# Middle key chunk summed in four quadrants of the array from the values themselves, and the last query tiles reordered

## The diff under test

A matmul of the middle chunk no longer takes all 128 tokens against 130 columns in which GpSimd has set the other batch's rows to zero; it takes 64 tokens, 64 features and 65 columns, so that two matmuls stand where one stood, and the tile vm and its selections are gone. The sums of batch b and head h lie in bank h XOR b, and the second head's middle chunk waits on the first head's. At the end of the queries TensorE takes the first half of the last transposition before the numerators of the last tile but one, and the second half behind them; the last tile's numerators go to projection banks and don't wait for the x ahead of them; VectorE normalises tile 15 before it centres the last half step, and places the third group one step earlier; GpSimd makes that group's rows. ScalarE saves a unit's embedded sums at the latest in step KSTEPS + 1, but for the last unit's.

```diff
@@ -311,6 +308,10 @@
 
             return 2 * BLOCKS * (chunk // BLOCKS) + BLOCKS + chunk % BLOCKS + 1
+
+        def sums_of(t, h):
+
+            return pj[h][:, :, :].rearrange("p a n -> p (a n)") if t == T - 1 else nd[:, h, :]
 
         def fetch(engine, n, part, expert=None):
...
@@ -457,34 +458,15 @@
 
-            def middle(u):
-
-                chunk = u * CH + MID
-                pool.wait_ge(v_in[chunk // THIRD % (VR * THIRDS)], 16 * (u // VR + 1))
-                if u >= VR:
-                    pool.wait_ge(kv_acc, summed_up(chunk - VR * CH))
-                for b in range(2):
-                    values = vs[:, u % VR * CH + MID, :].rearrange("p (h c) -> p h c", h=2)
-                    one = nc.gpsimd.affine_select(out=vm[:, u % VR, :, b, :], in_=values, pattern=[[0, 2], [0, VC]],
-                                                  compare_op=ALU.is_ge, fill=0.0, base=(HALF - 1, -HALF)[b],
-                                                  channel_multiplier=(-1, 1)[b])
-                one.then_inc(vm_set, 1)
-
-            middle(0)
             constants()
-            for m in range(KP + 1):
-                for u in range(1, UNITS):
-                    if m == (u * CH + MID) // BLOCKS - 1:
-                        middle(u)
-                c = m - A_HIGH // 2 - 1
-                if 0 <= c < WC:
-                    weight_low(0, c)
+            for c in range(WC):
+                weight_low(0, c)
             for t in range(T):
                     weight_low(2, t - C_SLOT - 1)
-                for r in range(EARLY):
+                for r in range(LAST):
                     first, end = RANKED[r]
...
@@ -577,22 +559,17 @@
                     if c == 0 and u >= 2:
                         pe.wait_ge(kv_copied, u - 1)
-                    if c == MID:
-                        pe.wait_ge(vm_set, u + 1)
+                    if c == MID and h == 1:
+                        pe.wait_ge(kv_acc, 2 * BLOCKS * m + j + 1)
                     for sg in range(2):
                         features = kp[:, s % FR, sg, j, :]
-                        bank = kv[u % 2][h]
-                        if c == MID:
-                            cols = slice(sg * 2 * VC, (sg + 1) * 2 * VC)
-                            values = vm[:, u % VR, h].rearrange("p b c -> p (b c)")
-                        else:
-                            b = 0 if c < MID else 1
-                            cols = slice((sg * 2 + b) * VC, (sg * 2 + b + 1) * VC)
-                            values = vs[:, u % VR * CH + c, h * VC:(h + 1) * VC]
-                        for rows in SIDES:
-                            last = nc.tensor.matmul(bank[rows, cols], features[:, rows], values,
-                                                    start=c == 0 and sg == 0, stop=c == CH - 1,
-                                                    skip_group_check=True)
+                        values = vs[:, u % VR * CH + c, h * VC:(h + 1) * VC]
+                        for cols_out in SIDES:
+                            for b, tokens in ((0, SIDES[0]), (1, SIDES[1])) if c == MID else ((int(c > MID), slice(0, P)),):
+                                cols = slice((b * 2 + sg) * VC, (b * 2 + sg + 1) * VC)
+                                last = nc.tensor.matmul(kv[u % 2][h ^ b][cols_out, cols], features[tokens, cols_out],
+                                                        values[tokens, :], start=c == 0 and sg == 0, stop=c == CH - 1,
+                                                        skip_group_check=True)
                     last.then_inc(kv_acc, 1)
 
...
@@ -631,7 +608,7 @@
                 if n < 2:
                     pe.wait_ge(kv_copied, UNITS)
-                else:
+                elif t < T - 1:
                     pe.wait_ge(x_set, t)
                 pe.wait_ge(ke_copied, (g + 1) * KD)
...
@@ -639,7 +616,7 @@
                         for b, rows in zip((first_b, second_b), SIDES):
-                            last = nc.tensor.matmul(nd[rows, h, cols], qp[:, n % FR, sg, j, rows],
+                            last = nc.tensor.matmul(sums_of(t, h)[rows, cols], qp[:, n % FR, sg, j, rows],
                                                     kvs[:, g * KD + j, b, sg, h * VE:(h + 1) * VE],
...
@@ -672,7 +649,7 @@
                     for i in range(2):
-                        last = nc.tensor.matmul(pj[1][:, 0, 0:1], rows, til0_b[:, t, i:i + 1], start=t + i == 0,
+                        last = nc.tensor.matmul(qt[0][:, 0, 0:1], rows, til0_b[:, t, i:i + 1], start=t + i == 0,
                                                 stop=t + i == T)
...
@@ -689,7 +666,7 @@
                 for _ in range(count):
-                    nc.tensor.matmul(pj[0][:, 0, :], ones[:, :], ones[:, :], start=True, stop=True)
+                    nc.tensor.matmul(pj[2][:, 0, :], ones[:, :], ones[:, :], start=True, stop=True)
 
...
@@ -700,11 +677,11 @@
                 if m < KP + T:
                     project(m)
-                if m == KP + T:
-                    numerate(2 * (m - 2 - KP))
-                    numerate(2 * (m - 2 - KP) + 1)
                 if KP < m <= KP + T:
                     turn(2 * m - 2)
+                    if m == KP + T:
+                        numerate(2 * (m - 2 - KP))
+                        numerate(2 * (m - 2 - KP) + 1)
                     turn(2 * m - 1)
                 if 1 <= m <= KP:
...
@@ -724,8 +701,7 @@
                         kv_embed(u)
             pe.wait_ge(moved0, LAST)
-            pe.wait_ge(early_rows, RANKED[EARLY][0])
-            pe.wait_ge(rows_set, RANKED[LAST][0] - RANKED[EARLY][0])
+            pe.wait_ge(early_rows, RANKED[LAST][0])
             invert_first(0, RANKED[LAST][0])
             keep_busy(4)
...
@@ -909,10 +885,10 @@
             def save_kv(u):
                 act.wait_ge(kv_acc, summed_up((u + 1) * CH - 1))
-                for h in range(2):
-                    into = kvs[:, u].rearrange("p b s c -> p s b c")[:, :, :, (E, VE)[h]:(E, VE)[h] + VC]
-                    sums = kv[u % 2][h][:, 0:4 * VC].rearrange("p (s b c) -> p s b c", s=2, b=2)
-                    last = nc.scalar.copy(into, sums)
+                for n in range(2):
+                    at, step = ((E, 4 * VE + VE - E), (VE, 4 * VE + E - VE))[n]
+                    into = strided(kvs[:, u, 0, 0, at:at + 1], (step, 2), (2 * VE, 2), (1, VC))
+                    last = nc.scalar.copy(into, kv[u % 2][n][:, 0:4 * VC].rearrange("p (b s c) -> p b s c", b=2, s=2))
                 last.then_inc(kv_copied, 1)
 
...
@@ -954,7 +930,7 @@
                     if s == 2 * (summed(u) + 2):
                         save_turned(u)
-                    if s == 2 * (summed(u) + 3):
+                    if s == (2 * (summed(u) + 3) if u == UNITS - 1 else min(2 * (summed(u) + 3), KSTEPS + 1)):
                         save_embedded(u)
                 t, late = divmod(s - KSTEPS - 5, 2)
...
@@ -1121,7 +1097,7 @@
                     dve.wait_ge(l_set, t - XO + 1)
-                values = nd[:, n, 0:4 * VE].rearrange("p (j c) -> p j c", c=VE)
+                values = sums_of(t, n)[:, 0:4 * VE].rearrange("p (j c) -> p j c", c=VE)
                 x_half = nc.vector.tensor_tensor(xo[:, t % XO, :, n, :], values,
...
@@ -1194,7 +1170,7 @@
                 then(nc.vector.tensor_scalar(posi[:, 1, tt], posi[:, 0, tt], P - 1, None, ALU.bitwise_and))
                 rows_of = nc.vector.tensor_copy(rowf[:, tt], posi[:, 1, tt])
-                if r < EARLY:
+                if r < LAST:
                     rows_of.then_inc(placed, 1)
                 else:
...
@@ -1207,10 +1183,13 @@
                 m, odd = divmod(s, 2)
                 t = m - 2 - KP
+                if s == STEPS - 1:
+                    normalise(t)
                 if s < STEPS:
                     centre(s)
                 if odd and t >= 0:
-                    normalise(t)
+                    if s != STEPS - 1:
+                        normalise(t)
                     dve.wait_ge(x_set, t + 1)
                     logits(t)
...
@@ -1228,11 +1207,9 @@
                     if s == 2 * (KP + end + 1) + 1:
                         route(r)
-                    if s == 2 * min(KP + end + 3, KP + T) + 1:
+                    if s == 2 * min(KP + end + 3, KP + T - 1) + 1:
                         place(r)
                         choose_first(r)
-                        if r == EARLY:
-                            rows(first, end)
             for n in range(2):
                 normalise_last(n)
                 if n == 0:

```

More of the change, by code:

```diff
@@ L70, in program @@
     LAST = len(RANKED) - 1
-    EARLY = LAST - 1
     TA = 8
@@ L154, in program @@
                 vs = a("vs", [P, VR * CH, 2 * VC])
-                vm = a("vm", [P, VR, 2, 2, VC])
                 xo = a("xo", [P, XO, 4, 2, VE])
@@ L270, in program @@
         v_in = [sem(f"v_in{i}") for i in range(VR * THIRDS)]
-        vm_set = sem("vm_set")
         q_in = [sem(f"q_in{i}") for i in range(QR)]
```

(4 more changed lines are left out.)

## The program it belongs to

```python
def phi(x):
    proj = np.einsum('bhsd,df->bhsf', x, w_phi)
    proj = proj - np.max(np.abs(proj), axis=-1, keepdims=True)
    return np.concatenate([np.exp(proj), np.exp(-proj)], axis=-1)
q_p, k_p = (phi(q), phi(k))
kv = np.einsum('bhsf,bhsd->bhfd', k_p, v)
z = np.sum(k_p, axis=2)
num = np.einsum('bhsf,bhfd->bhsd', q_p, kv)
den = np.einsum('bhsf,bhf->bhs', q_p, z)[..., None] + 1e-06
...
expert_idx = np.argmax(logits, axis=1)
```

## Where the time went without the edit

| What | Value |
|---|---|
| median of three runs | 794.53 us |
| the profiled execution's own time, its span | 797.76 us, 796.0 us |
| TensorE matmul busy | 776.5 us (98%) |
| VectorE, ScalarE, GpSimd busy | 353.0, 242.5, 265.5 us |
| chain that ended last | PE 89%, DVE 5%, issue 2% |
| summing of keys, 65 columns (x1024 records) | 36.4 us busy |
| summing of keys, middle chunk, 130 columns (x128 records) | 10.0 us busy |
| selection of the middle values on GpSimd (x16) | 4.5 us busy |
| granted TensorE clock, 150.7 to 153.7, 153.7 to 156.9, 156.9 to 159.1 us | 1.00, 0.68, 0.69 |

### One profiled run, no edit

The page is one execution under the profiler, slowest core; times in us unless marked ns, Lnnn a source line. Parts: engine busy times, 40 slices in busy tenths (PEclk is TensorE's granted clock), DMA queues, the critical chain, the costliest instruction groups (busy, mean ns, idle before and its releaser), DMA issues.

```text
span 796.0 us, 16877 instructions
## 1 busy us (share of the span) xinstructions
PE 776.5 (98%) x6536; PEld 697.4 (88%) x6536; DVE 353.0 (44%) x683; ACT 242.5 (30%) x483; POOL 265.5 (33%) x261
## 2 busy tenths in 40 slices
PE   8999999789999999999999999999999999999996
PEld 7998988778888888888888889989999899999994
DVE  6676899775454354444544552212302223022120
ACT  6787766524221245022232200121111112111111
POOL 2131324337691599355565960010010000100001
PEclk9999999999999999999999999999999999999999
DMA  7754373136743366134334303010011100100001
GB/s 206 245 159 171 94 228 108 56 91 228 254 156 133 119 239 238 60 134 177 128 138 154 137 15 70 25 44 24 27 40 27 40 26 17 49 0 13 28 1 40
DMA packets 51846, 82.41 MB, mean 104 GB/s; under 512 B 6528, under 2 KB 28160, under 8 KB 51008
## 3 DMA queue, kind: packets, MB, share of 16 engines
q1 hardware_dynamic: 37008, 38.56, 15.3%
q10 hardware_dynamic: 10752, 31.56, 11.0%
q0 software_dynamic: 4016, 11.29, 4.3%
HBM read 65.39 MB, written 16.01 MB: 102 GB/s over the span
## 4 chain that ended last, share of the span: by engine, by line
PE 89%; DVE 5%; issue 2%; DMA 1%; ACT 1%; POOLq 0%; POOL 0%; DVEq 0%; SPq 0%; ACTq 0%
PE up L822 9%; PE up L824 9%; PE up L823 9%; PE hp L764 6%; PE yp L791 6%; PE hp L765 6%; PE hp L766 6%; PE yp L789 6%; PE yp L790 6%; PE kv L593 4%; PE pj L567 3%; PE ht L774 3%; PE nd L642 2%; PE op L838 2%; PE op L840 2%
## 5 line engine op out<-in xcount | busy, mean ns | idle before, releaser
L430 POOL TENSOR_TENSOR w<-raw,w 128x512 fp32r<-128x512 f32 x144 | 181.2, 1298 | 151.3 <-ACT w L942 148.8
L942 ACT CAST w<-raw 128x512 fp32r<-128x512 f32 x144 | 80.6, 619 | 187.7 <-DMA raw<-w 161.2
L535 POOL DMA_INDIRECT out<-os_,tag_s x18 | 17.5, 972 | 298.2 <-ACT os_ L1038 256.0
L1404 DVE TENSOR_TENSOR m<-up,m 128x384 f32<-128x384 f32 x36 | 20.1, 557 | 174.4 <-PE up L824 174.4
L822 PE MATMUL up<-yh,w 128*128 128x384 f32 x288 | 96.8, 336 | 0.0
L824 PE MATMUL up<-yh,w 128*128 128x384 f32 x288 | 96.4, 335 | 0.0
L823 PE MATMUL up<-yl,w 128*128 128x384 f32 x288 | 96.3, 334 | 0.0
L764 PE MATMUL hp<-w,xh 128*128 (+1 forms) x200 | 80.8, 404 | 1.3 <-DVE xl L1282 1.3
L1023 ACT COPY m<-up 128x384 f32<-128x384 f32 x36 | 17.4, 482 | 210.6 <-PE up L824 210.6
L789 PE MATMUL yp<-w,hh 128*128 (+1 forms) x200 | 80.5, 402 | 0.0
L765 PE MATMUL hp<-w,xl 128*128 (+1 forms) x200 | 78.6, 393 | 0.0
(11 more groups left out here) (211 smaller groups left out, 1440.8 us busy)
## 6 DMA issues: line engine op xcount, KB each, us to landing
raw<-w ACTq DMA_DIRECT2D x24, 1024.0 KB, 7.0
raw<-w SPq DMA_DIRECT2D x8, 1024.0 KB, 6.4
ys<-yo SPq DMA_DIRECT2D x25, 256.0 KB, 2.9
raw<-wx ACTq DMA_DIRECT2D x6, 1024.0 KB, 6.0
kr<-kx SPq DMA_DIRECT2D x24, 192.0 KB, 4.2
vs<-v SPq DMA_DIRECT2D x24, 192.0 KB, 3.9
qr<-qx SPq DMA_DIRECT2D x18, 256.0 KB, 4.2
xd<-xo SPq DMA_DIRECT2D x18, 256.0 KB, 2.8
```

Of the source, the lines that this page charges most:

```text
L430: nc.gpsimd.tensor_tensor(half(m, LO)[:, cols], fetched(m)[:, cols], half(m, HI)[:, cols], ALU.subtract).then_inc(w_low, 1)
L942: nc.scalar.copy(half(n, HI)[:, cols], fetched(n)[:, cols]).then_inc(w_hi, 1)
```

## On the chip

Change in run time: -0.30%.

| | Kernel before | Changed kernel |
|---|---|---|
| median, measured beside each other | 797.58 us (19 runs, 794.34 to 800.14) | 795.49 us (19 runs, 793.21 to 797.43) |
| ratio, 95% interval | | 0.9970 (0.9957 to 0.9983) |
| profiled span | 796.0 us | 793.8 us |

The change gains 0.3%, about 2.4 us (0.0030 times 797.6; the interval is 1.4 to 3.4 us). The median before that the prediction started from, 794.53 us, came from the first three of these runs, and in all 19 it is 3.05 us higher.

A forecast was written before the change was run, and what follows sets the result against it. TensorE was taken to set the pace in the key stage, and a chain through numerators, VectorE and a gather at the seam to the experts; +0.7 - 0.8 - 3.2 = -3.3 us gave 791.2 us, range 789.6 to 793.2.

The forecast's parts named there:

- the key stage: Middle chunks before the queries: sixteen records of 65 columns at 31.6 ns cost 0.05 us more, sixteen times, +0.7 us.
- The change of stages: From keys to queries: TensorE's 0.94 us wait for an earlier unit's embedded sums mostly goes, -0.8 us.
- The end of the queries: Last query step: TensorE's 3.06 us idle time shrinks as VectorE normalises tile 15 before centring, -3.2 us.
- the placing of tokens hides: Case at the end of the queries: up to -3.9 us instead of -3.2 us.
- VectorE as the limit: End of the queries: VectorE's centring, placing and two normalisations end near 159.2 us, against 162.4 before.
- The rival: Middle chunks: quadrants don't overlap, 68 ns a record, 1.09 instead of 0.46 us each, +10 us, near 801 us; slower given 0.06.

## Afterwards

### Why the prediction was right and wrong

**Outcome.** A gain of 3.3 us was forecast, from 794.5 to 791.2 us, with a range of 789.6 to 793.2; measured were 797.58 us before and 795.49 us after, a ratio of 0.9970, or 2.4 us. The direction was right, and the time lay outside the range. Most of the miss, 3.05 of 4.3 us, is the time from which the sum started: three runs of the kernel before had a median of 794.53 us, nineteen have 797.58. The range left too little room for this, although the profiled execution of the same kernel had taken 797.76 us. The other 1.2 us can't be told from noise, since 3.3 us lies within the measured 1.4 to 3.4 us. In the sum itself the step that failed to the bad side is the key stage, put at +0.7 us where the traces show +1.8.

**Main cause of the outcome.** Two parts of the change gain, the reordered end of the queries and the embedded sums saved earlier, and the third, the middle chunk in quadrants, gives about half back. With the old middle chunk put back and all else changed, the kernel was 5.3 us faster than before (ratio 0.9933, 0.9912 to 0.9955); with the quadrants too it is 2.4 us faster; with the quadrants alone it was 3.9 us slower (ratio 1.0049, 1.0027 to 1.0072).

**The step that failed: the key stage.** The prediction said that sixteen records of 65 columns at 31.6 ns each cost 0.05 us more than eight of 130, +0.7 us in all. From the third projection to the first of the queries the key stage took 62.41, 63.06 and 61.93 us in three kernels with quadrants and 60.28, 60.66, 60.52, 61.43 and 60.31 us in five without, 1.8 us more in the mean (62.47 against 60.64). The difference is made up of longer steps and of halts.

The longer steps: one with a middle chunk measured 2.48 or 2.63 us against 2.44, depending on where the middle chunk lies in it. Seven of the eight steps count, since the first is hidden behind another wait (from the third projection to the fifth both kernels took 6.90 us); in the profiled execution of the changed kernel they add up to 0.8 us (four times 0.19, two times 0.04, and the last as before). The size was nearly right, but by luck, since the pace was not 31.6 ns. In all three kernels with quadrants the sixteen records of a middle chunk (but for one with a halt in it) start within 0.24 us, four at a time within 0.02 us, where the old eight mostly take 0.34 us from the first start to the last. What costs are the changes between matmuls over 128 and over 64 tokens: 0.15 us from start to start, into the middle chunk and out of it, where the old one has 0.05 and 0.10 us, and the two records behind the way out take 0.11 us in place of 0.06. A middle chunk with other chunks on both sides thus loses 0.1 us in all. At the edge of a step it has only one such side, and is 0.05 us cheaper than the old one. A kernel that only had the wait between the two heads added kept 2.44 us where the middle chunk is the second or third, so the wait is not the cause.

The halts: TensorE stood between matmuls that wait for nothing, 0.79 and 0.18 us in the changed kernel, and was slower for some records behind them. An estimate of what they cost, from the steps with a halt against the same steps without one, is 1.5, 2.1 and 1.0 us in the three kernels with quadrants and 0.2, 0.6, 0.5, 1.4 and 0.3 us in the five without. The prediction took its rate from rows in which TensorE had no halt. That the quadrants bring more of them is not shown, since the ranges overlap; but the runs lost 2.2 us at the least with the quadrants alone, so the 0.8 us of longer steps are not their whole cost.

**The change of stages.** Forecast -0.8 us for the embedded sums saved before two exponentials; the stretch from the first query projection to the first numerators went from 9.33 to 8.42 us, and did so when this part was made alone. Right, at 0.91 us.

**The end of the queries.** Forecast -3.2 us, with -3.9 us named if the placing of tokens hides, and VectorE as the limit behind the reordering. The placing hid: VectorE placed the third group from 155.46 to 157.0 us, while TensorE was at its numerators and the half transposition until 157 us. TensorE was still the limit: the last normalisation waited 0.33 us for its numerators. The last x came 12.44 us behind the start of the last projection instead of 16.53. From that projection to the first expert matmul, the four kernels with the old end took 26.10, 25.33, 27.08 and 26.67 us, the four with the new end 22.02, 22.39, 22.39 and 22.02: 4.1 us less in the mean. So this term was under-sized by 0.9 us. Part of it is the clock. Behind the old idle time of 3 us the granted clock of TensorE was 0.68 in the kernel before, a mean of its levels of 1.2 and 2.4 GHz; behind the short gaps of the changed kernel it stays at 1.00. These rows of the windows view give us of the stretch, busy time of TensorE, its weight loads, VectorE, ScalarE and GpSimd, then the granted clock, the DMA share and GB/s. The kernel before:

```profile
150.70:153.70 3.00, 0.00 (x0) 0.00 (x0) 2.86 (x7) 0.17 (x2) 0.00 (x0) 1.00 0.00 0
153.70:156.90 3.20, 3.15 (x65) 3.03 (x65) 0.25 (x1) 0.71 (x2) 0.00 (x0) 0.68 0.29 86
```

The changed kernel:

```profile
152.80:154.10 1.30, 0.66 (x4) 0.42 (x4) 1.23 (x5) 0.16 (x2) 0.03 (x1) 1.00 0.01 2
154.10:156.40 2.30, 2.24 (x65) 2.19 (x66) 2.13 (x9) 1.69 (x4) 0.00 (x0) 1.00 0.38 114
```

The idle engine cost 3.06 us by itself, and then 0.9 us more in the 64 records behind it (3.17 against 2.25 us). The prediction named this and gave it no term in its sum. Three kernels with that gap took 3.17, 3.88 and 4.16 us for these records, but a fourth, with the quadrants alone, took 2.25 us behind the same gap, at a granted clock of 1.00. It tells the two parts from each other: its 25.33 us to the first expert matmul are 2.9 to 3.3 us more than with the new end, which is mostly the order, and 0.8 us less than in the kernel before, which is mostly the clock. The Trainium skill, "TensorE: Matmul & The Clock Gate", section "Why this matters for your kernels", advises against idle gaps between bursts of matmuls for this reason; three of these four traces agree.

**The sum, mended.** +1.8 in the key stage, -0.9 at the change of stages, -4.1 at the end of the queries give -3.2 us, within the measured 1.4 to 3.4 us; the forecast of -3.3 us had two errors, +0.7 for +1.8 and -3.2 for -4.1, that cancelled each other by luck.

**The rival.** It was said that quadrants which don't overlap would take 1.09 us a middle chunk and add 10 us. They do overlap: four records start within 0.02 us, and a step with two middle chunks is at most 0.61 us longer than one with none (2.63 against 2.02), for sixteen records more. The Trainium skill, "TensorEngine Tiling (Array Packing)", section "Gotcha 1: PSUM Pressure", says that different row tiles can't access one PSUM bank at the same time; the change keeps to that by putting the two batches' sums into different banks, and no run here tried them in one.

**What stays open.** The reordered end alone gained 2.0 us (1.0 to 3.1), less than the 4.1 us that its trace shows, and the quadrants alone lost 3.9 us (2.2 to 5.7), more than the 1.8 us of the traces. The third projection started at 10.94 to 11.48 us in the four profiled executions with the old end and at 11.85 to 13.96 us in the four with the new one. The reordered end does nothing there, and eight executions can't tell a hidden cost of it from chance; if it is a cost, it would explain the missing 2 us, but the 5.3 us gained with both other parts and without the quadrants speak against it. The stretch from the first expert matmul to the end took 622.1 to 624.1 us, not in step with what was changed. Such shifts are as large as what is left over, but the timed runs have no traces that would show it. How the quadrants' cost is shared between the longer steps and the halts is known for the profiled executions only.

### What to carry to other kernels

Tiles of 64 rows were cheap in themselves here (sixteen records in 0.24 us against eight of twice the columns in 0.34 us), but each way into and out of them cost up to 0.1 us between matmuls over 128 rows. Count the changes, not only the records, and place such tiles beside others of 64 rows. A wait of TensorE at a seam is worth more than its idle time, since the matmuls behind it may run at a lower clock; reorder the engine that releases it first. Where the effect is a few microseconds, make each part of a change alone, and take the starting time from many runs: three runs were 3 us off here.

### What the runs showed of the hardware

- A change between matmuls over 128 rows and over 64 has a price. From start to start it was 0.15 us into the 64 rows and 0.15 us out of them in all three kernels with quadrants, where the same places had 0.05 and 0.10 us with 128 rows throughout; among the quadrants four records start within 0.02 us.
- TensorE halts in rows of matmuls without a wait: 0.01, 0.01, 0.28, 0.28 and 1.08 us at the same place of the old program in five executions, 0.50 and 0.79 us at one place of the program with quadrants. There was none at the latter place when 2 MB of weights were asked for later, and one of 0.52 us came at 36.94 us. The Trainium skill, "Runtime: NRT & Kernel Launch", section "Instruction fetch mechanics", says that an engine's sequencer fetches its own instructions by DMA in blocks and that this is mostly hidden. The profile has 51 and 52 packets in such a queue (q8); from 25.4 to 27.6 us, around the 0.79 us halt, the data queue alone took 68% of the DMA engines. A packet of that queue started 1.4 to 2.3 us before each of the nine halts of 0.18 us or more in the key stages, the one with idle DMA engines too, but many such packets had no halt behind them. If the halts are these fetches, which no run proved, they are not hidden there.
- The first matmuls of the kernel can run at half their pace for a while: the first projection took 1.16 us in two executions and up to 2.08 us in others, and in two executions the first 64 records of the key sums took 3.66 us in place of about 2.3. The granted clock is shown as 1.00 for these stretches in all but the kernel with the later fetch, which has 0.76 from 6.0 to 9.3 us.
- In four of the eight executions the granted clock fell to a mean of 0.88 between 170 and 184 us, in the first expert matmuls, and the stretch to the end took 623.8 to 624.1 us; in the other four it stayed at 1.00, with 622.1 to 622.8 us. It happened with quadrants and without, with the old end and with the new one.
